# First chunk's attention on one core: weighing in two 64-column tiles, float32 sinks, early splits on GpSimd, table load first, lighter waits at step changes

### Which function is being tuned?

```python
scores = (q @ k.T) / sqrt(64)                       # q, k, v: (2, 8, 768, 64)
scores = where(pos_k < 4 or 0 <= pos_q - pos_k < 128, scores, -1e9)
a = exp(scores - scores.max(-1)); a = a / (a.sum(-1) + 1e-9)
x = (a @ v) as (1536, 512)
h = x @ w_in;   y = (h * sigmoid(1.702 * h)) @ w_out            # w_in 512x2048
out = (sigmoid(y @ w_gate) * (y @ w_val)) @ w_out2              # w_gate, w_val 512x1536
```

### What does the change do?

- Weighing in chunk 0: each head's values (64 columns) meet only that head's weights (128 columns moved) and write their own half of the rows, in place of both heads' values against both heads' weights. x is then one block of 128 rows, so its high and low parts take one instruction each for a group, where they took two.
- The sinks of chunk 0 are copied once as float32 and multiplied with unsplit values; the two split copies and the low-part subtraction are gone.
- The high parts of tiles 3 and 4 of q, k and v are made on GpSimd; `v_sinks` for the later tiles is made there later.
- ScalarE does one exponential on a blank column at the start; five idle TensorE products open the kernel in place of twelve.
- Hidden products of steps 0 and 1 come in another order.
- Weighing, transposing and its splits of one slot before the step change are moved to the first quantum of step 15; the first hidden product of a chunk waits for the squashing of the step before and the gated product one step further back; the second batch's value sinks are loaded after chunk 0's attention.

```diff
+def products_at(c, q):
+    late = (OFF_WEIGH, OFF_TRANSPOSE, OFF_PT)
+    moved = [(off, HOLE - 1) for off in late] if q == first_quantum(c, LAST_UP) and c < NCH - 1 else []
+    return [(off, n) for off, n in parts_at(c, q) if n != HOLE - 1 or off not in late] + moved
...
-QK_SPLIT_IN = {8: 6, 9: 7, 13: 8, 15: 9}
-V_SPLIT_IN = {10: 6, 11: 7, 16: 8, 17: 9}
...
-        IDLE_AT_START = 12
+        IDLE_AT_START = 5
...
+        def rounded(eng, out, whole):
+            return eng.tensor_copy(out, whole) if eng is nc.gpsimd else eng.activation(out, whole, ACT.Copy)
...
             load_early_v(0)
-            load_v_sinks(0)
             load_early_q(1)
             load_early_k(1)
+            load_v_sinks(0)
             load_early_v(1)
...
-            load_v_sinks(1)
             for step in range(RING, LOADED):
                 load_weights(step)
+
+            sp.wait_ge(group_summed, CHUNK_UNITS // GROUP)
+            load_v_sinks(1)
...
-            v_sinks(pool, 0)
-            pool.wait_ge(v_sinks_ready, 1)
             then(pool.memset(masks[:, FIRST, 1, :], 0.0))
...
-            for step in range(2):
+            for step in range(EARLY_WEIGHTS - 1):
                 early_weights_high(step)
                 weights_low(step)
-            qk_low_parts(FIRST_HALF)
-            qk_low_parts(FIRST_HALF + 1)
-            early_weights_high(2)
-            weights_low(2)
-            v_low_parts(FIRST_HALF)
-            v_low_parts(FIRST_HALF + 1)
+            for hh in range(FIRST_HALF, FIRST_HALF + 2):
+                qk_high_parts(pool, hh)
+                qk_low_parts(hh)
+            early_weights_high(EARLY_WEIGHTS - 1)
+            weights_low(EARLY_WEIGHTS - 1)
+            for hh in range(FIRST_HALF, FIRST_HALF + 2):
+                v_high_part(pool, hh)
+                v_low_parts(hh)
+            for hh in range(FIRST_HALF + 2, FIRST_HALF + 4):
+                qk_high_parts(pool, hh)
+                qk_low_parts(hh)
             k_sinks(pool, 0)
+            v_sinks(pool, 0)
+            pool.wait_ge(v_sinks_ready, 1)
             for hh in range(FIRST_HALF + 2, FIRST_HALF + 4):
-                qk_low_parts(hh)
-            for hh in range(FIRST_HALF + 2, FIRST_HALF + 4):
+                v_high_part(pool, hh)
                 v_low_parts(hh)
...
-            def early_sinks_high(g):
+            def copy_early_sinks(g):
                 wait_from(act, group_summed, g - 1)
-                act.activation(pt_sink[0:GROUP * NS, g % 2, :], ps[0:GROUP * NS, EARLY_SINK_BANK, 0:P], ACT.Copy)
-                act.activation(pt_sink[64:64 + GROUP * NS, g % 2, :], ps[0:GROUP * NS, EARLY_SINK_BANK, 0:P],
+                act.activation(pt_sink_whole[0:GROUP * NS, g % 2, :], ps[0:GROUP * NS, EARLY_SINK_BANK, 0:P],
                                ACT.Copy).then_inc(sinks_copied, 1)
...
+            def early_x_high(g):
+                t, pairs = g // 2, slice(2 * (g % 2), 2 * (g % 2) + 2)
+                act.wait_ge(group_summed, g + 1)
+                act.activation(x_hi[:, pairs, P * t:P * t + P], ps[:, o_bank(g), 0:2 * P].rearrange("r (j s) -> r j s", j=2),
+                               ACT.Copy).then_inc(x_hi_ready, 2)
...
             act.wait_ge(blanks_ready, 1)
+
+            act.activation(warm[:, :], guarded[:, 0:1], ACT.Exp)
+            act.wait_ge(blanks_ready, 2)
             for m in range(EARLY_SLOTS):
...
-                if m in QK_SPLIT_IN:
-                    qk_high_parts(QK_SPLIT_IN[m])
                 if group_weighed_in(m) is not None:
-                    x_high(group_weighed_in(m))
-                if m in V_SPLIT_IN:
-                    v_high_part(V_SPLIT_IN[m])
+                    early_x_high(group_weighed_in(m))
...
-            def early_sinks_low(g):
-                dve.wait_ge(sinks_copied, g + 1)
-                dve.tensor_tensor(pt_sink[32:32 + GROUP * NS, g % 2, :], ps[0:GROUP * NS, EARLY_SINK_BANK, 0:P],
-                                  pt_sink[0:GROUP * NS, g % 2, :].bitcast(F32), ALU.subtract).then_inc(sinks_split, 1)
...
+            def early_x_low(g):
+                at = (slice(0, P), slice(2 * (g % 2), 2 * (g % 2) + 2), slice(P * (g // 2), P * (g // 2) + P))
+                dve.wait_ge(x_hi_ready, 2 * (g + 1))
+                dve.tensor_tensor(x_lo[at], ps[:, o_bank(g), 0:2 * P].rearrange("r (j s) -> r j s", j=2), x_hi[at].bitcast(F32),
+                                  ALU.subtract).then_inc(x_ready, 2)
...
-                for tile in range(max(t - 1, 0), t + 1):
-                    last = pe.matmul(o, early_values(tile)[:, P * j:P * j + P], pt[:, :, tile % 2, :],
-                                     start=p % 2 == 0 and tile == max(t - 1, 0), stop=False, skip_group_check=True)
+                first = max(t - 1, 0)
+                for tile in range(first, t + 1):
+                    for odd in range(2):
+                        at = P * j + D * odd
+                        last = pe.matmul(o[D * odd:D * odd + D, :], early_values(tile)[:, at:at + D], pt[:, odd, tile % 2, :],
+                                         start=p % 2 == 0 and tile == first, stop=False, skip_group_check=True)
...
-                        last = pe.matmul(ps[:, bank, of * 2 * P:of * 2 * P + 2 * P], v_sink_hl[:, heads, :].rearrange("s h d -> s (h d)"),
-                                         pt_sink[:, g % 2, :].unsqueeze(1).broadcast_to([SINK_ROWS, 2, P]),
-                                         start=False, stop=of == 1, skip_group_check=True)
+                        last = pe.matmul(ps[:, o_bank(g), of * P:of * P + P], v_sink_raw[:, heads, :].rearrange("s h d -> s (h d)"),
+                                         pt_sink_whole[:, g % 2, :], start=False, stop=of == 1, skip_group_check=True)
...
-                    wait_from(pe, g_ready, step if r == 0 else step - 1)
+                    if r == 0:
+                        wait_from(pe, squash_done, step)
+                        wait_from(pe, g_ready, step - 1)
+                    else:
+                        wait_from(pe, g_ready, step - 1)
...
             def attention_at(c, q):
-                for off, n in parts_at(c, q):
+                for off, n in products_at(c, q):
...
             early_hidden(0, KT - 1, whole)
+            for k in range(KT - 1):
+                early_hidden(1, k, whole)
             for k in range(KT):
-                early_hidden(1, k, whole)
-            for step in range(2):
-                for k in range(KT):
-                    if step == 0 and k % 2 == 0:
-                        pe.wait_ge(x_ready, 4 * READY_TILES + 2 + k)
-                    early_hidden(step, k, rest)
+                if k % 2 == 0:
+                    pe.wait_ge(x_ready, 4 * READY_TILES + 2 + k)
+                early_hidden(0, k, rest)
+            early_hidden(1, KT - 1, whole)
+            for k in range(KT):
+                early_hidden(1, k, rest)
```

More of the change, by code:

```diff
@@ L151, in build @@
         inverse = sb("inverse", [P, 4])
+        warm = sb("warm", [P, 1])
         probs_n = sb("probs_n", [P, 4, 2 * P])
@@ L159, in build @@
         pt_sink = sb("pt_sink", [SINK_ROWS, 2, P], F32R)
+        pt_sink_whole = sb("pt_sink_whole", [SINK_ROWS, 2, P])
         ps = ctx.enter_context(nc.psum_tensor("ps", [P, 8, 512], F32))
@@ L211, in build @@
         sinks_copied = sem("sinks_copied")
-        sinks_split = sem("sinks_split")
         pt_copied = sem("pt_copied")
@@ L287, in v_sinks, with qk_high_parts, v_high_part @@
                               ALU.subtract).then_inc(v_sinks_ready, 1)
+        def rounded(eng, out, whole):
+            return eng.tensor_copy(out, whole) if eng is nc.gpsimd else eng.activation(out, whole, ACT.Copy)
+        def qk_high_parts(eng, hh):
+            t, half = divmod(hh, 2)
+            heads = slice(half * GROUP, half * GROUP + GROUP)
+            own = slice(t % 2 * P, t % 2 * P + P)
+            eng.wait_ge(qk_loaded[half], 32 + 64 * (t - READY_TILES))
+            if t == READY_TILES:
+                rounded(eng, k_hi[:, heads, own], k_raw[:, heads, :]).then_inc(qk_high, 2)
+                return
+            if t > READY_TILES + 1:
+                eng.wait_ge(scored, GROUP * (hh - 1))
+            rounded(eng, q_hl[:, heads, :], q_raw[:, heads, :]).then_inc(qk_high, 1)
+            rounded(eng, k_hi[:, heads, own], k_raw[:, heads, :]).then_inc(qk_high, 1)
+        def v_high_part(eng, hh):
+            t, half = divmod(hh, 2)
+            heads = slice(half * GROUP, half * GROUP + GROUP)
+            eng.wait_ge(v_loaded, 16 * (t - READY_TILES + 1))
+            if t > READY_TILES + 1:
+                eng.wait_ge(group_summed, hh - 1)
+            rounded(eng, v_hl[:, t % 2, heads, 0:D], v_raw[:, heads, :]).then_inc(v_high, 1)
         @block.sync
@@ L494, in _ @@
         def _(act):
[L495 to L515, removed]
             def weights_high(step):
@@ L519, in weights_high @@
                 act.wait_ge(w_loaded[slot], 16 * (step // RING + 1))
```

(48 more changed lines are left out.)

### What does the profiler show before the change?

How to read it: one execution, slowest core, us unless ns; L and a number is a source line. 1 busy time by engine, 2 the same in 40 slices (tenths; PEclk the granted TensorE clock), 3 DMA queues, 4 the chain that set the end, 5 groups by cost and what they waited for, 6 DMA issues and landing times.

```text
span 686.3 us, 10067 instructions
## 1 busy us (share of the span) xinstructions
PE 670.1 (98%) x3424; PEld 544.8 (79%) x3424; DVE 255.5 (37%) x711; ACT 383.0 (56%) x816; POOL 343.6 (50%) x414
## 2 busy tenths in 40 slices
PE   8879999999999999999999999999999999999998
PEld 5558888887888887888887888888788888888886
DVE  4993444444443333434434433333232222311112
ACT  4995667676565564666667656655344444433321
POOL 5354466474556552655556555553255446455530
PEclk9999999999999999999999999999999999999999
DMA  6560332534342131424243334211142243322001
GB/s 238 147 221 32 123 105 96 168 108 123 123 135 82 63 108 61 148 99 137 81 151 140 103 111 139 77 58 41 57 154 92 96 136 127 126 100 93 1 0 62
DMA packets 23138, 73.13 MB, mean 107 GB/s; under 512 B 3344, under 2 KB 3728, under 8 KB 23088
## 3 DMA queue, kind: packets, MB, share of 16 engines
q1 hardware_dynamic: 22800, 71.96, 31.4%
q10 hardware_dynamic: 288, 0.53, 0.2%
HBM read 69.34 MB, written 3.15 MB: 106 GB/s over the span
## 4 chain that ended last, share of the span: by engine, by line
PE 90%; DVE 1%; ACT 1%; issue 0%; ACTq 0%
PE ps L931 23%; PE ps L932 22%; PE ps L933 22%; PE ps L1006 5%; PE ps L1007 5%; PE ps L1008 5%; PE ps L853 1%; PE ps L917 1%; PE ps L918 1%; PE ps L854 1%; PE ps L916 1%; PE ps L864 1%; PE ps L863 1%; PE ps L925 1%; DVE g_lo L740 0%
## 5 line engine op out<-in xcount | busy, mean ns | idle before, releaser
L461 POOL TENSOR_TENSOR w_lo<-w_raw,w_hi 128x256 fp32r<-128x256 f32 (+1 forms) x336 | 277.6, 859 | 272.5 <-ACT w_hi L522 272.2
L931 PE MATMUL ps<-x_hi,w_hi 128*128 128x512 f32 (+2 forms) x488 | 197.3, 404 | 0.8 <-issue 0.8
L932 PE MATMUL ps<-x_lo,w_hi 128*128 128x512 f32 (+2 forms) x488 | 189.9, 389 | 0.0
L933 PE MATMUL ps<-x_hi,w_lo 128*128 128x512 f32 (+2 forms) x488 | 189.6, 389 | 0.0
L522 ACT ACTIVATE w_hi<-w_raw 128x1024 fp32r<-128x1024 f32 (+1 forms) x81 | 101.2, 1249 | 42.1 <-PE ps L1008 26.8
L735 DVE SCALAR_TENSOR_TENSOR ps<-squashed,ps 128x512 f32<-128x512 f32 x84 | 58.2, 692 | 152.0 <-PE ps L933 88.4
L546 ACT ACTIVATE g_hi<-ps 128x512 fp32r<-128x512 f32 x84 | 50.2, 598 | 110.7 <-DVE ps L735 110.7
L933 PEld LDWEIGHTS ps<-x_hi,w_lo 128*128 128x128 f32 x488 | 91.7, 188 | 19.8
L931 PEld LDWEIGHTS ps<-x_hi,w_hi 128*128 128x128 f32 x488 | 91.8, 188 | 14.7 <-issue 1.6
L932 PEld LDWEIGHTS ps<-x_lo,w_hi 128*128 128x128 f32 x488 | 92.2, 189 | 12.7
L931 PE MATMUL ps<-g_hi,w_hi 128*128 128x512 f32 x192 | 75.5, 393 | 2.6 <-DVE g_lo L740 2.5
(11 more groups left out here) (96 smaller groups left out, 848.7 us busy)
## 6 DMA issues: line engine op xcount, KB each, us to landing
w_raw<-in_w SPq DMA_DIRECT2D x36, 768.0 KB, 4.3
w_raw<-in_w SPq DMA_DIRECT2D x48, 512.0 KB, 3.2
k_raw<-in_k_t SPq DMA_DIRECT2D x36, 128.0 KB, 4.3
q_raw<-in_q_t SPq DMA_DIRECT2D x32, 128.0 KB, 4.0
out_x<-out_sb SPq DMA_DIRECT2D x12, 256.0 KB, 2.2
v_raw<-in_v_t SPq DMA_DIRECT2D x9, 256.0 KB, 3.8
k_window<-in_k_early SPq DMA_DIRECT2D x3, 520.0 KB, 3.5
out_sb<-in_q_early SPq DMA_DIRECT2D x3, 256.0 KB, 4.7
```

What stands on the lines that cost most here:

```text
L461: pool.tensor_tensor(w_lo[:, slot, at:at + part], w_raw[:, slot, at:at + part], w_hi[:, slot, at:at + part].bitcast(F32), ALU.subtract).th ...
L931: pe.matmul(ps[:, bank, to], hi, act_hi, start=first, stop=False, skip_group_check=True)
L932: pe.matmul(ps[:, bank, to], hi, act_lo, start=False, stop=False, skip_group_check=True)
L933: return pe.matmul(ps[:, bank, to], lo, act_hi, start=False, stop=last, skip_group_check=True)
```

### What were the times without the change?

| what | value |
| --- | --- |
| median of 3 runs | 688.57 us (688.52 to 691.91) |
| profiled execution's own time / its span | 688.28 us / 686.3 us |
| PE (TensorE) busy, whole span | 670.1 us (98%) |
| DVE (VectorE) / ACT (ScalarE) / POOL (GpSimd) busy | 255.5 / 383.0 / 343.6 us |
| PE granted clock in every stretch asked for | 1.00 |
| 25 to 30 us: busy PE, DVE, ACT, POOL; PE instructions | 4.47, 4.57, 4.59, 0.70 us; 28 |
| 30 to 35 us | 4.61, 4.66, 4.89, 2.92 us; 29 |
| 35 to 40 us | 3.45, 4.72, 4.28, 4.86 us; 21 |
| 45 to 50 us | 3.49, 4.55, 4.92, 2.13 us; 22 |
| 100 to 686 us: PE busy | 580.72 of 586 us |

### Faster or slower?

Run time went down by 1.6%.

The changed kernel takes 677.19 us (677.1 to 679.75, 4 runs) against 688.55 us beside it: a ratio of 0.9836, with a 95% interval of 0.981 to 0.9862. The profiled execution took 677.1 us with a span of 675.3 us, 11.0 us less than the span before.

What follows compares the result with a forecast made beforehand. No single engine was taken to bound the opening attention of chunk 0, with TensorE busy without a break behind it. Start 2, pace 4.5 and afterwards 2.4 made about 9 us saved: 679.7 us, range 675.5 to 684.5.

Steps and rivals of the forecast that it cites:

- No single engine bounds the opening: Opening attention of chunk 0: TensorE, VectorE and ScalarE hand each pair of heads round, each over 90% busy at best.
- Start: Before the first scores: seven fewer idle products and no table load after the first maximum save 1.3 to 3 us, likely 2.
- Pace: Scores of 16 pairs in chunk 0: from 2.58 us a pair to 2.2 to 2.4, some 4.5 us in all.
- The ten splits on ScalarE: Opening: ScalarE loses all ten, which stand where the pace slackens to 21 or 22 TensorE instructions in 5 us.
- TensorE gains only if the two 64-column products overlap: Weighing in chunk 0: TensorE loses time only with overlap; otherwise it holds about 2.33 us a pair.
- Afterwards: TensorE's g_lo waits and step changes: hidden-product order about 0.5, moved products perhaps 1.4, chunk change 0.5; 2.4 us.
- The way to the slower side: Main loop start: GpSimd's longer queue delivers splits or early weights late, TensorE waits, about 692.5 us; slower by over 0.5%: 0.03.

### Why was the prediction right?

It said 679.7 us within 675.5 to 684.5, and 677.19 us was measured. Direction and place of the gain were right; the sum of about 9 us was 2.4 short of the 11.4 measured, and most of what it lacked lies behind the opening (1.9 counted, 3.98 measured). For the opening it had 2 + 4.5 + 0.5 = 7.0 us, and the trace shows 7.05. That this came so near is partly luck: the first scores start 2.42 us earlier, the 16 pairs take 3.39 less, and the end of the opening gave 1.24 where 0.5 was counted. The main cause of the outcome is that the opening attention ends 7.05 us earlier, and most of that is the lighter work for each group of four heads: with the weighing, the two halves of x and the split sinks put back, everything else kept, the kernel took 682.0 us, and its opening ended 4.30 us later.

- **No single engine bounds the opening.** Right. TensorE's wait for VectorE's maxima was 6.3 us before, 6.0 with the whole group's work put back, 4.0 with only x in two halves, and 2.1 in the changed kernel. But this wait is not the price. With the weighing and the halves of x put back and the sinks left float32, TensorE waited only 2.4 us for the maxima, and the opening still ended 4.55 us later: TensorE itself had more to do, 1.03 us a pair for the weighing in place of 0.66 and 1.03 a group for the sinks in place of 0.71.
- **Start, likely 2 us.** Right: with twelve idle products and the late table load put back the kernel took 680.0 us and the opening ended 2.11 us later. The two were not run apart. The first scores themselves moved by 2.42, the second pair by 1.05, the third and fourth by 2.05. The five idle products end at 3.81 and not near 3.4, since the first ones come 0.43 us apart.
- **Pace, 2.2 to 2.4 us a pair and 4.5 us in all.** The pace was right (2.35), the gain over 15 intervals was 3.39 us. What is shown of the mechanism is one instruction in place of two: x_lo on VectorE costs 420 ns for 128 rows and 418 for 64. With x in two halves put back alone (x_lo on VectorE, x_hi on ScalarE) the kernel took 679.1 us, 2.19 us later at the end of the opening: half of the 4.30. Which of the two engines carried this, no run tells; that ScalarE took other work back without a slower pace (next point) speaks for VectorE. The other 2.1 us are the split sinks and the 64-column products together; no run separated them.
- **The ten splits on ScalarE stand where the pace slackens.** Not borne out as a cause. With the splits back on ScalarE the kernel took 677.9 us against 677.2, and the scores of pairs 4 to 15 ran no slower (25.15 and 25.51 us; 26.38 in another run of the same opening, so differences of up to 0.9 us are scatter). ScalarE had the room with the lighter work for a group; whether the splits cost something in the old, heavier pipeline was not tried. The profile named what ended a wait (VectorE's maxima), and that was the better guide than which extra work stood in the same 5 us.
- **TensorE gains only if the two 64-column products overlap.** They do: a pair's weighing in 64-column products took 0.66 us where the 128-column products, moving twice as much each, took 1.03, a ratio of 1.56. The Trainium skill, TensorEngine Tiling (Array Packing), Theoretical Speedup, gives up to 2 times for a dimension of 64 or less; the 1.56 stays under it. The float32 sinks went the other way, from 0.58 to 0.71 us a group.
- **Afterwards, 2.4 us, of which 0.5 lie in the opening.** Mis-sized, and the term that made the forecast too long. The step changes after the opening were taken as 1.9 us; the trace shows 1.88 at two changes from the first layer to the gated steps and 1.41 at two changes of chunk, and a kernel with these two edits taken back took 680.5 us and was 3.23 us later at its end. For the gated steps the prediction took the waits that the profile lists (0.69 us each) as the price, and for the changes of chunk 0.5 in all, less than the two waits of 0.40 listed there. TensorE's products start 0.23 to 0.24 us apart but are drawn 0.40 long, so a listed wait starts 0.16 late, and the first product behind it holds up the next by 0.09 more: 0.93 for a listed 0.68, where 0.95 was measured.
- **A drift of 0.7 us** in the woven steps of chunks 0 and 1 stays unexplained: the kernel with the step edits taken back gains it over the kernel before too.
- **The way to the slower side**, GpSimd late with its longer queue: it did not come. Behind the opening no wait of TensorE for GpSimd is listed. GpSimd lengthened VectorE's guard instructions (the two-element step that keeps a sum from zero) about as much before (5.7 us over 16) as after (5.1), where 16 undisturbed ones would take 16 x 0.165 = 2.6.

### What carries over to other kernels?

In a ring of engines that hand work round, count instructions, not rows: here one instruction over 128 rows in place of two over 64, on VectorE and on ScalarE, gave 2.2 us of 7. A wait names the engine that ended it, but its length is not what a change there will give: with the weighing and the halves of x put back these waits grew by 0.3 us where the opening lost 4.55. Work that an engine takes in its gaps can cost nothing, and moving it away then gains nothing: ten splits off ScalarE did not quicken the pairs. Where a pipelined engine restarts at a stage change, the true price is the shift of the following work between two traces, not the listed wait.

### What did the hardware show that was not expected?

In these traces a two-element VectorE instruction from SBUF to SBUF waits out the GpSimd instruction that is running. Timeline of the changed kernel, VectorE:

```profile
40.10 0.78 DVE L710 TENSOR_SCALAR guarded<-total 128x2 f32<-128x2 f32 x1
40.97 0.17 DVE L726 RECIPROCAL ps<-guarded 128x2 f32<-128x2 f32 x1
41.11 0.43 DVE L693 CUSTOM_DVE_ANT_0 scores<-ps,masks 128x260 f32<-128x260 f32 x1
```

and GpSimd, in the same view:

```profile
39.57 1.28 POOL L471 TENSOR_TENSOR k_lo<-k_raw,k_hi 128x512 fp32r<-128x512 f32 x1
40.93 1.26 POOL L474 TENSOR_TENSOR q_hl<-q_raw,q_hl 64x512 fp32r<-64x512 f32 x1
```

The guard ends at 40.88, 0.03 us after GpSimd's subtraction at 40.85, in place of about 0.17 us after its own start; the reciprocal that writes PSUM and the masking that reads PSUM run at their usual length beside the next GpSimd instruction. The Trainium skill, SBUF — State Buffer, section SBUF: two separate sides, has an exclusive lock on a port pair shared by the two engines, held for a whole instruction; these rows agree.

TensorE's first products came at about half their later pace in both kernels. Read one by one, the idle products of a row start 0.43 us apart after the first: in the kernel before up to the tenth, at 5.32, in the changed kernel up to the last of the four behind the first scores, at 6.35. After that they come 0.23 to 0.24 apart. The granted clock is 1.00 in all these rows, so they do not say why. Timeline of the kernel before, and then of the changed one:

```profile
1.31 4.92 PE L826 MATMUL ps<-x_hi 128*128 128x512 f32 x12 [1.31 <-POOL x_hi L403]
...
6.80 1.19 PE L826 MATMUL ps<-x_hi 128*128 128x512 f32 x4
```

```profile
1.31 2.50 PE L851 MATMUL ps<-x_hi 128*128 128x512 f32 x5 [1.31 <-POOL x_hi L438]
...
4.91 2.07 PE L851 MATMUL ps<-x_hi 128*128 128x512 f32 x4
```

So the twelve idle products had hidden a slow stretch that the short start lays on the first scores: their four passes took 1.24 us and the four idle products behind them 2.07, against 0.71 and 1.19 in the kernel before, and the second pair started at 6.91. The stretch varies: in the run with the splits on ScalarE the same four idle products took 1.20 and the second pair started at 5.96, in the run with the step changes taken back 1.20 and 6.07. In the run with the splits on ScalarE TensorE's granted clock also fell to about half after it had stood for 1.83 us; after a wait of 1.3 us in the changed kernel it stayed at 1.00.
